# Attention and experts in one block, early transposes behind attention's last product; expert loop with x and h transposed together, last tile outside

**Profile.** One profiled execution on the slowest core, in us unless ns is written; L12 is line 12 of the kernel. 1 busy time (PEld: TensorE's weight loads), 2 busy tenths in 40 slices (PEclk: granted clock), 3 DMA queues, 4 the chain that ended last, 5 costly groups with the idle time before them and its releaser, 6 DMA issues. The chain is left out here.

```text
span 856.7 us, 14360 instructions
## 1 busy us (share of the span) xinstructions
PE 836.5 (98%) x5400; PEld 536.4 (63%) x5401; DVE 465.8 (54%) x669; ACT 400.5 (47%) x572; POOL 332.3 (39%) x323
## 2 busy tenths in 40 slices
PE   6999999999999999999999998999999999999995
PEld 6887877878878788788788774533333333333331
DVE  4676776766767757767777563622332422323322
ACT  4655655655655656565565551324233232242230
POOL 6574375365366357347338310021222221221211
PEclk8999999999999999999999998999999999999997
DMA  7332333242242284332561006576616373110100
GB/s 277 111 91 103 113 118 97 98 140 69 97 147 63 98 81 145 110 132 70 215 214 41 13 18 221 215 248 230 220 37 205 113 273 124 37 32 19 37 24 18
DMA packets 54327, 100.92 MB, mean 118 GB/s; under 512 B 27589, under 2 KB 27589, under 8 KB 54280
## 3 DMA queue, kind: packets, MB, share of 16 engines
q1 hardware_dynamic: 50712, 90.03, 32.1%
q0 software_dynamic: 3568, 10.23, 3.6%
HBM read 90.78 MB, written 9.99 MB: 118 GB/s over the span
## 5 line engine op out<-in xcount | busy, mean ns | idle before, releaser
L844 DVE TENSOR_REDUCE negmax<-psum 128x1 f32<-128x1152 f32 x144 | 195.3, 1357 | 103.4 <-PE psum L518 86.8
L658 ACT ACTIVATE probs<-psum,negmax 128x1152 f32<-128x1152 f32 x128 | 156.6, 1224 | 56.1 <-DVE negmax L844 51.9
L518 PE MATMUL psum<-kstack,qstack 128*128 128x384 f32 x768 | 169.3, 356 | 2.6 <-ACT probs L658 2.2
L543 PE MATMUL psum<-ident,probs 128*128 128x128 f32 x1152 | 160.8, 276 | 3.2 <-ACT probs L658 2.8
L543 PEld LDWEIGHTS psum<-ident,probs 128*128 128x128 f32 x1152 | 134.4, 142 | 15.7 <-issue 6.2
L518 PEld LDWEIGHTS psum<-kstack,qstack 128*128 128x128 f32 x768 | 130.3, 191 | 10.4 <-ACT probs L658 9.6
L1323 PE MATMUL psum<-wbuf,shared 128*64 x288 | 130.1, 605 | 3.8 <-DVE second L1515 3.8
L1325 PE MATMUL psum<-second,shared 128*64 128x512 f32 x288 | 130.1, 605 | 0.0
L653 ACT ACTIVATE pT<-psum 128x512 f32<-128x512 f32 x160 | 95.2, 595 | 69.8 <-PE psum L543 68.8
L1304 PE MATMUL psum<-wbuf,xgT 128*64 x288 | 127.4, 595 | 0.3 <-issue 0.3
L1306 PE MATMUL psum<-second,xgT 128*64 128x512 f32 x288 | 127.4, 595 | 0.0
(11 more groups left out here) (243 smaller groups left out, 977.1 us busy)
## 6 DMA issues: line engine op xcount, KB each, us to landing
wbuf<-in_w SPq DMA_DIRECT2D x64, 512.0 KB, 4.4
qraw<-in_q_t SPq DMA_DIRECT2D x32, 576.0 KB, 4.3
kraw<-in_k_t SPq DMA_DIRECT2D x32, 576.0 KB, 6.2
vraw<-in_v_t SPq DMA_DIRECT2D x16, 576.0 KB, 4.1
x_rows<-x_out SPq DMA_DIRECT2D x32, 128.0 KB, 2.0
second<-in_w SPq DMA_DIRECT2D x8, 512.0 KB, 7.3
x_rows<-x_out SPq DMA_DIRECT2D x32, 16.0 KB
e_rows<-early_rows SPq DMA_DIRECT2D x4, 72.0 KB, 3.8
```

The lines of the kernel that those rows point to most:

```text
L518: last = nc.tensor.matmul(dst[:, third, 0:THIRD], qstack[p % 2][:, part, tile_cols(side, i)], kstack[p % 2][:, side, third * THIRD:(third ...
L543: last = nc.tensor.transpose(dst[:, i * P:(i + 1) * P], probs[side][:, i, c * P:(c + 1) * P], ident[:])
L658: nc.scalar.activation(probs[side][:, i, :].rearrange("p (a b) -> p a b", a=3), slot(f, i)[:, :, 0:THIRD], ACT.Exp, bias=negmax[:, p % 2, ...
L844: nc.vector.tensor_reduce(negmax[:, p % 2, col:col + 1], slot(f, i)[:, :, 0:THIRD], AX.XY, ALU.max, negate=True).then_inc(max_ready, 1)
```

**Old kernel.**

- time, median of 3 runs: 859.22 us (855.77 to 859.75)
- the profiled execution's own time: 858.52 us
- its span: 856.7 us
- PE busy (TensorE matmul): 836.5 us, 98% of the span
- DVE (VectorE), ACT (ScalarE), POOL (GpSimd) busy: 465.8, 400.5, 332.3 us
- waits of PE after 500 us: 3.8 us at L1323 for DVE second L1515; 2.9 us at L1213 (block change); 0.4 us at L1257 for DVE codes L1400; 0.3 us at L1304
- PE busy and granted clock, 515 to 520 us: 5.00 of 5 us, 1.00
- the same, 520 to 525 us: 2.13 of 5 us, 0.75
- the same, 525 to 530 us: 4.62 of 5 us, 0.56
- the same, 530 to 540 us: 10.00 of 10 us, 1.00
- the same, 600 to 840 us: 237.67 of 240 us, 1.00
- the same, 840 to 857 us: 9.71 of 17 us, 0.70

**Task.**

```python
def _attn_ref(q, k, v):                      # 4 x 8 x 1152 x 64
    q_pool = q.reshape(B, H, S // 2, 2, D).mean(axis=3)
    scores = scale * np.matmul(q_pool, k.transpose(0, 1, 3, 2))
    scores = scores - np.max(scores, axis=-1, keepdims=True)
    attn = np.exp(scores)
    attn = attn / (np.sum(attn, axis=-1, keepdims=True) + 1e-09)
    return np.matmul(attn, v)

def _moe_ref(x, w_gate, w_local, w1, w2):    # x 4 x 576 x 512, w1 8 x 512 x 1024, w2 8 x 1024 x 512
    for b in range(B):
        prev_e = -1
        for s in range(S):
            fresh_e = argmax(logits[b, s])
            e = fresh_e if s == 0 or local_gate[b, s] < 0.5 else prev_e
            prev_e = e
            p = softmax(logits[b, s])
            h = np.maximum(x[b, s] @ w1[e], 0.0)
            out[b, s] = p[e] * (h @ w2[e])
```

**Modification.** The barrier and block end between attention and experts go: each engine runs its experts program straight behind its attention program. The early transposes write to PSUM banks 5 and 4 in place of 7 and 5, and three of the early tile's products move ahead of `rows()`. SyncE waits for the early gather before it loads expert weights. In the loop, TensorE does layer 1 of t, layer 2 of t-1, then the transposes of x of t+1 and of h of t. The copy of the transposed x, 512 columns by VectorE before, is cut in two of 256, one by ScalarE and one by VectorE; the copies of the transposed h start after half of the transposes each. The last tile is taken out of the loop: two products of its layer 1, layer 2 of the tile before, the rest of layer 1, transposes, layer 2.

```diff
@@ experts: banks
-    h_ps, hT_ps, xT_ps, y_ps = psum[:, 0:2, :], psum[:, 2:4, :], psum[:, 4, :], psum[:, 5, :]
+    h_ps, hT_ps, xT_ps, y_ps = psum[:, 0:2, :], psum[:, 2:4, :], [psum[:, 4, :], psum[:, 7, :]], psum[:, 5, :]
-    early_xT_ps, early_y_ps = [psum[:, 7, :], psum[:, 5, :]], [psum[:, 7, :], psum[:, 6, :]]
+    early_xT_ps, early_y_ps = [psum[:, 5, :], psum[:, 4, :]], [psum[:, 7, :], psum[:, 6, :]]
@@ experts: sync
+        sp.wait_ge(const.early_gathered, 16 * EARLY)
         for e in range(2):
             load(e, in_turn=False)
@@ experts: scalar
+        def save_x(t):
+            act.wait_ge(xT_full, t + 1)
+            nc.scalar.activation(xgT[:, 0:DC // 2, :].rearrange("p c d -> p (c d)"), xT_ps[0][:, 0:2 * P], ACT.Copy).then_inc(xT_saved_a, 1)
...
-        count = tile_count(act)
+        last = tile_count(act, less=1)
         copy_second1(0, first=True)
-        with act.Fori(0, SLOTS) as t:
-            with act.If(t < count):
+        save_x(0)
+        save_h(0)
+        copy_second1(1)
+        save_x(1)
+        save_hT(0)
+        with act.Fori(1, SLOTS) as t:
+            with act.If(t < last):
                 save_h(t)
                 copy_second1(t + 1)
+                save_x(t + 1)
                 save_hT(t)
+        save_h(last)
+        save_hT(last)
@@ experts: tensor
         def transpose_x(t):
             pe.wait_ge(gathered, 16 * (t + 1))
             for c in range(DC):
-                last = nc.tensor.transpose(xT_ps[:, c * P:(c + 1) * P], xg[:, c * P:(c + 1) * P], ident[:])
+                last = nc.tensor.transpose(xT_ps[c // 2][:, c % 2 * P:(c % 2 + 1) * P], xg[:, c * P:(c + 1) * P], ident[:])
             last.then_inc(xT_full, 1)
...
         def layer2(t, expert):
+            pe.wait_ge(second2_ready, t + 1)
             pe.wait_ge(hT_saved_a, t + 1)
-            pe.wait_ge(hT_saved_b, t + 1)
-            pe.wait_ge(second2_ready, t + 1)
             for c in range(FC):
+                if c == FC // 2:
+                    pe.wait_ge(hT_saved_b, t + 1)
...
         early_transpose_x(0)
         early_transpose_x(1)
+        early_layer1(0, 0, 3)
         rows()
-        early_layer1(0, 0, 8)
+        early_layer1(0, 3, 8)
         totals_of_lanes()
...
         with pe.Fori(1, SLOTS) as t:
-            with pe.If(t < count):
+            with pe.If(t < last):
                 now, before = experts_of(t)
                 layer1(t, now)
+                layer2(t - 1, before)
                 transpose_x(t + 1)
-                layer2(t - 1, before)
                 transpose_h(t)
-        _, before = experts_of(count)
-        layer2(tile_count(pe, less=1), before)
+        now, before = experts_of(last)
+        layer1(last, now, 0, 2)
+        layer2(tile_count(pe, less=2), before)
+        layer1(last, now, 2, 2 * DC)
+        transpose_h(last)
+        layer2(last, now)
@@ experts: vector
         with dve.Fori(2, SLOTS) as t:
-            with dve.If(t < count):
+            with dve.If(t < last):
                 save_h(t)
                 save_x(t + 1)
+                save_hT(t)
                 save_y(t - 1)
-                save_hT(t)
                 copy_second2(t)
-        save_y(tile_count(dve, less=1))
+        save_y(tile_count(dve, less=2))
+        copy_second2(last)
+        save_h(last)
+        save_hT(last)
+        save_y(last)
@@ build: one block; each engine's program of attention, then that of experts
+    @block.tensor
+    def _(pe):
+        attend[2](pe)
+        apply[2](pe)
```

More of the change, by code:

```diff
@@ L127, in numbered, with attention @@
     return rounds, turns
-def attention(nc, ctx, const, q_t, k_t, v_t, gates, w1, w2):
+def attention(nc, ctx, whole, const, q_t, k_t, v_t, gates, w1, w2):
     def sb(name, shape, dt=F32):
@@ L134, in sem @@
     def sem(name):
-        return ctx.enter_context(nc.semaphore(name))
+        return whole.enter_context(nc.semaphore(name))
     ident, ident_b = const.ident, const.ident_b
@@ L266, in tail_cols, with sp_program @@
         return slice(at, at + P)
-    block = ctx.enter_context(nc.Block())
-    @block.sync
-    def _(sp):
+    def sp_program(sp):
         def load_q(p, side):
@@ L404, in rest_k, with pool_program @@
         return unit.tensor_tensor(kstack[buf][DH:P, side], kraw[DH:P, side], kstack[buf][DH:P, side].bitcast(F32), ALU.subtract)
-    @block.gpsimd
-    def _(pool):
+    def pool_program(pool):
         def split_q(p, side):
@@ L500, in _, with pe_program @@
                 early_gather()
-    @block.tensor
-    def _(pe):
+    def pe_program(pe):
         def score(f, i):
@@ L646, in _, with act_program @@
                     weigh_tail(f)
-    @block.scalar
-    def _(act):
+    def act_program(act):
         def save_t(f, c):
@@ L702, in _, with dve_program @@
                 nc.scalar.activation(e_exp[:], e_exp[:], ACT.Exp).then_inc(e_exp_done, 1)
-    @block.vector
-    def _(dve):
+    def dve_program(dve):
         c, tt, ts, steps = const, nc.vector.tensor_tensor, nc.vector.tensor_scalar, [0]
@@ L944, in _, with experts @@
                 save_o_tail(f)
-def experts(nc, ctx, const, w1, w2, out):
+    return sp_program, pool_program, pe_program, act_program, dve_program
+def experts(nc, ctx, whole, const, w1, w2, out):
     def sb(name, shape, dt=F32):
@@ L1031, in experts @@
     gathered, scattered = sem("gathered"), sem("scattered")
-    xT_full, xT_saved = sem("xT_full"), sem("xT_saved")
+    xT_full, xT_saved_a, xT_saved_b = sem("xT_full"), sem("xT_saved_a"), sem("xT_saved_b")
     h_full, h_saved_a, h_saved_b = sem("h_full"), sem("h_saved_a"), sem("h_saved_b")
@@ L1052, in tile_count, with sp_program @@
     def tile_count(eng, less=0):
-        return eng.value_load(counts[0:1, less:less + 1], min_val=TOK // P - less, max_val=SLOTS - less)
-    @block.sync
-    def _(sp):
+        return eng.value_load(counts[0:1, less:less + 1], min_val=TOK // P - EARLY - less, max_val=SLOTS - less)
+    def sp_program(sp):
         def load(e, in_turn):
@@ L1144, in _, with act_program @@
         pool.wait_ge(scattered, 16 * count)
+        pool.wait_ge(gathered, 16 * count + 16)
         pool.wait_ge(early_out, 16 * EARLY)
-    @block.scalar
-    def _(act):
+    def act_program(act):
         def save_early_xT(j):
@@ L1180, in save_h @@
             nc.scalar.activation(h[:, 0:HALF], h_ps[:, 0, :], ACT.Relu).then_inc(h_saved_a, 1)
+        def save_x(t):
+            act.wait_ge(xT_full, t + 1)
+            nc.scalar.activation(xgT[:, 0:DC // 2, :].rearrange("p c d -> p (c d)"), xT_ps[0][:, 0:2 * P], ACT.Copy).then_inc(xT_saved_a, 1)
         def save_hT(t):
-            act.wait_ge(hT_full, t + 1)
+            act.wait_ge(hT_full, 2 * t + 1)
             nc.scalar.activation(hT[:, 0:4, :].rearrange("p c d -> p (c d)"), hT_ps[:, 0, :], ACT.Copy).then_inc(hT_saved_a, 1)
@@ L1220, in early_layer1 @@
                     pe.wait_ge(const.early_loaded, 16 * 2 * DC)
+                    pe.wait_ge(early_xT_saved, j + 1)
+                if n == DC and j == 0:
                     pe.wait_ge(early_xT_saved, EARLY)
@@ L1293, in transpose_x, with layer1 @@
             for c in range(DC):
-                last = nc.tensor.transpose(xT_ps[:, c * P:(c + 1) * P], xg[:, c * P:(c + 1) * P], ident[:])
+                last = nc.tensor.transpose(xT_ps[c // 2][:, c % 2 * P:(c % 2 + 1) * P], xg[:, c * P:(c + 1) * P], ident[:])
             last.then_inc(xT_full, 1)
[L1297 to L1308, removed]
+        def layer1(t, expert, first=0, end=2 * DC):
+            if first == 0:
+                pe.wait_ge(w_ready, expert + 1)
+                pe.wait_ge(second1_ready, t + 1)
+                pe.wait_ge(xT_saved_a, t + 1)
+                pe.wait_ge(xT_saved_b, t + 1)
+            for n in range(first, end):
+                half, c = n // DC, n % DC
+                at = c * FF + half * HALF
+                nc.tensor.matmul(h_ps[0:ROWS, half, :], xgT[:, c, 0:ROWS], wbuf[:, bass.ds(weights_at(expert) + at, HALF)],
+                                 start=(c == 0), stop=(c == DC - 1))
+                done = nc.tensor.matmul(h_ps[ROWS:P, half, :], xgT[:, c, ROWS:P], second1[:, at:at + HALF],
+                                        start=(c == 0), stop=(c == DC - 1))
+                if c == DC - 1:
+                    done.then_inc(h_full, 1)
         def transpose_h(t):
@@ L1315, in transpose_h @@
                 last = nc.tensor.transpose(hT_ps[:, c // 4, (c % 4) * P:(c % 4 + 1) * P], h[:, c * P:(c + 1) * P], ident[:])
-            last.then_inc(hT_full, 1)
+                if c % 4 == 3:
+                    last.then_inc(hT_full, 1)
         def layer2(t, expert):
+            pe.wait_ge(second2_ready, t + 1)
             pe.wait_ge(hT_saved_a, t + 1)
-            pe.wait_ge(hT_saved_b, t + 1)
-            pe.wait_ge(second2_ready, t + 1)
             for c in range(FC):
+                if c == FC // 2:
+                    pe.wait_ge(hT_saved_b, t + 1)
```

(44 more changed lines are left out.)

**Outcome.** Run time went down by 1.4%.

The changed kernel takes 845.5 us (median of 4 runs, 844.96 to 847.68) beside 858.75 us for the kernel before (4 runs): a ratio of 0.9856 with a 95% interval of 0.9826 to 0.9886. It is faster by 1.4%. The profiled execution of the changed kernel took 847.68 us, the longest of the four, and its span is 845.9 us, 10.8 us less than the 856.7 us before.

The account below looks back on a forecast made before the run. The prediction took TensorE, busy for 98% of the span, to bound the kernel before and after. It summed 859.2 - 4.9 (seam) - 3 (loop) - 3.5 (end) = 847.8 and said 848.5 us, range 843 to 855.

Parts of the forecast that it names:

- The seam: Between attention and experts: without the barrier, transposes start at once and three products fill the routing-code wait; 4.9 us gained.
- The loop: In the experts loop: one group of transposes in place of two saves about 0.18 us a turn, 3 us in 16 turns.
- The 0.15 us of the first product behind a switch: In the loop: the first product after each transpose group takes 0.57 us against 0.42; one group fewer saves 0.15 us.
- a little in the transposes: In the loop: a small saving in the transposes beside the 0.15 us, together about 0.18 us a turn.
- The end: At the last tile: removing the second2 wait and slow products, less the cost of leaving the loop, gains 3.5 us.
- six products at 0.84 us: At the end: after the 3.8 us wait for second2, six products run at 0.84 us in place of 0.42.
- 3 us on a chance: On leaving the loop before the last tile: if the gap also lowers the clock, it costs 3 us more.
- The way to slower: In the loop: x copies don't fit, 0.8 us in each of 16 turns; exit drops the clock; near 866 us.

**Why the prediction was right.**

The forecast was 848.5 us in a range of 843 to 855; 845.5 us was measured. TensorE is the bound throughout, and the main cause of the gain is that it neither stands nor runs at half clock between attention and experts: with the barrier alone put back, the stretch from attention's last product to layer 1 of tile 0 was 39.3 us again, against 34.2 in the changed kernel and 39.25 before. That is 5.0 of the 10.8 us between the two profiled spans. The second part is the loop with 4.3 us, the third the end with 2.6. Attention itself ended 1.1 us later in the profile after, which takes 1.1 us off the sum.

- **The seam, forecast 4.9 us, measured 5.0.** Right in size and in its parts: transposes at once, three products in the wait for the routing codes, and only 0.2 us given back behind them. With the products put back behind the routing rows the stretch was 35.75 us. So 3.5 us need only the barrier's end (0.8 of them idle time, most of the rest half clock), and the 1.5 us of the new order need it too: with the barrier back and the new order kept, the order was worth nothing.
- **The loop, forecast 3 us, measured 4.3, and 5.1 without an accident.** Right mechanism, the term was too small: 0.18 us a turn was taken, 0.30 came (15.65 to 15.35 us). The 0.15 us of the first product behind a switch was right; the step that was mis-sized is "a little in the transposes", which was 0.15 us and not 0.03, since h's eight transposes take 0.87 us behind x's and 1.02 behind a product. With x's transposes put back between the layers, a turn took 15.65 us again. In the profiled execution the rows x of tile 1 came 0.41 us late, which made one turn 0.86 us longer; in the others with the same loop they did not. The halved copies of x did fit behind h's transposes, as forecast: they ended at 797.99 us, 0.3 us ahead of layer 1. No run has the new order with the whole copy, so that it had to be halved is not shown.
- **The end, forecast 3.5 us, measured 2.6.** To TensorE's last product it is 3.1 us; behind it the output took 0.5 us longer, and that part lay anywhere from 5.6 to 6.0 us in the other variants. The wait of 3.8 us went. The forecast counted six products at 0.84 us; there were five and a first one of 1.11, together 2.6 us over full clock, so its 6.5 us is right as a sum. The gap of 1.94 us in place of an estimated 1.6 (five empty turns at VectorE's 0.53 us less 1 us hidden) is near by luck. On TensorE an empty turn took 0.75 us, and 1.3 us of register loads and waits stood between the loop and the next product; against that, the empty turns began 3.3 us ahead of the end of the transposes, not 1. The price of the gap was read wrongly, too. With TensorE's bound cut so that no empty turn is left, a wait of 2.07 us for second2 stood in its place and the stretch was 25.8 us either way (without a fall of the clock). At full clock the gap's own 1.9 us cost nothing: VectorE's copy ends no earlier. What cost time was the half clock behind it, 27.2 - 25.8 = 1.4 us in the changed kernel's profile, where the forecast put 3 us on a chance. Without empty turns and with twice the products of layer 1 in front, the stretch was 24.1 us. So the way out of the loop costs 3.1 us in the changed kernel's profile, 1.4 of them by the clock and 1.7 by the gap or the wait in its place, which only both edits together removed.
- **The way to slower**, copies of x that don't fit and a drop of the clock: the first did not happen, the second did, for 1.4 us. The forecast's figure for it, near 866 us, comes out only without the loop's own gain of 3 us; with that gain, 0.8 us in each of 16 turns and 3 us for the clock give 847.8 + 12.8 + 3 = 863.6 us.
- **The medians lie further apart (13.25 us) than the profiled spans (10.8).** The profiled execution was the longest of the changed kernel's four, 847.68 us at a mean granted clock of 0.991; the other three, at 0.992, 0.994 and 0.995, took 845.67, 845.34 and 844.96 us. The order fits the clock, but there are no traces that would say where they were faster; this part is open. Where attention ends differs by up to 3.5 us between kernels whose code up to there is the same; the clock near the start goes with much of it (last section).

The time of a single variant was a weaker witness than its trace. The kernel with the barrier back had a median of 847.4 us, 3.2 us below the 850.6 that 5.1 us more at the seam should give. In its profile attention ended 2.3 us earlier than in the changed kernel's, the loop had no late rows (0.9 us), and the end ran at full clock (1.4 us); these three make up for nearly all of the seam.

**What to carry to other kernels.**

Where one engine is busy for 98% of the span, look for the places where it stands for 2 to 4 us, and count the products at half clock behind each as part of its price: here the barrier's 2.87 us of idle time cost 3.5 us by itself and 5 us with work ready to fill in. Put like work next to like: one switch from products to transposes and back cost TensorE 0.3 us a turn. A loop with a fixed bound and a condition inside is not free on the way out, but before removing its empty turns see what else ends at that time: here a copy on another engine did, and only both edits together brought time. Compare stretches of a trace between the same two events rather than single medians when the effects are of 1 to 5 us, and look for waits that only one of the traces has.

**What the runs showed of the hardware.**

**The clock behind a gap is not the same from run to run.** With the same code and nearly the same gap behind the loop, 1.94 us in the changed kernel and 1.91 us with the barrier back, the first was followed by windows at 0.81 and 0.77 of the clock and the second stayed at 1.00. A gap of 2.42 us (routing rows first) also left it at 1.00, the barrier's 2.87 us lowered it both times. A gap of 1.93 us behind the loop with the routing rows first was followed by 0.74 and 0.84 (814 to 822 us), and the wait of 2.07 us with the loop's bound cut to 17 left it at 1.00. So the length of the gap alone does not tell. The rows, first of the changed kernel, then of the one with the barrier back:

```profile
814.00:818.00 4.00, 2.32 (x8) 0.80 (x10) 3.44 (x4) 0.00 (x0) 1.97 (x2) 0.81 0.20 66
818.00:822.00 4.00, 4.00 (x16) 1.25 (x14) 0.00 (x0) 0.00 (x0) 1.03 (x1) 0.77 0.17 66
```

```profile
818.00:822.00 4.00, 3.90 (x20) 1.26 (x18) 1.41 (x2) 0.00 (x0) 1.34 (x2) 1.00 0.18 52
```

The Trainium skill, in "TensorE: Matmul & The Clock Gate", The HAM clock gate, says that the monitor's window runs free and doesn't reset when the kernel starts, so that where a change of the clock falls depends on how the work lies to it. These rows agree with that as far as they go: it fell behind 1.93 and 1.94 us and not behind 1.91, 2.07 and 2.42. They don't show that this is the reason.

**The start of the kernel varies in the same way.** Between 15 and 20 us, in code that is the same, the clock was 0.50 in the changed kernel and 1.00 with the bound cut to 17, where attention's last product came at 517.63 us, not 521.13. It isn't all of it: with the bound cut and four steps of layer 1 in front the clock there was 0.86, and attention's last product still came at 520.48 us.

**An empty turn of a loop costs TensorE three quarters of a microsecond, and VectorE half of one.** These are the instructions of TensorE's loop (L1377) and its condition (L1378) in the changed kernel, from 808 to 817 us: count, shortest, median and longest in ns, first and last start.

```profile
L1377 PEldq COMPARE_BRANCH  x6: 86/218/228, 810.5 to 814.3; - x6
L1377 PEldq MOVE  x5: 29/29/37, 810.9 to 813.8; - x5
L1378 PEldq COMPARE_BRANCH  x5: 214/214/218, 810.9 to 813.9; - x5
```

The five turns start from 810.9 to 813.8 us, about 0.75 us apart, and 0.43 us of each is its two branches. They begin while TensorE still multiplies: h's transposes start only at 812.71 us. The last branch ends at 814.4 us, and the first product behind the loop starts at 815.68 us, so what shows as a gap of 1.94 us is the end of a longer run. On VectorE the turns lie 0.53 us apart, with branches of 0.06 us. The Trainium skill, in "Advanced Engine Details and Errata", Control Flow Timing, gives about 108 ns for a compare-and-branch; the traces show about twice that on TensorE and about half of it on VectorE.
